# First solve joined to 32 on TensorE instead of VectorE, two gram groups moved into the second chunk's chain, loads one after the other

## The edit

For the first pair the join to 32 is no longer made on VectorE. `UP` transposes half of the inverse, `J1` multiplies by the corner blocks on TensorE, ScalarE copies the product into a block diagonal (`turned`), `J2` multiplies again and VectorE subtracts the result from `xt`, each for 16 of the 32 matrices: those of chunk 0 ahead of its chain, those of chunk 1 inside it. `CR` on ScalarE lays the corner blocks out. The copy `LOW` of the first solve goes to GpSimd. The gram groups `GG` (2, 1) and (3, 1) move from ahead of the solve to behind H2 and H3 of chunk 1, with banks 1 and 4. HY of chunk 0 stands behind H1 of chunk 1. The fillers (matmuls `F` on constant data) become fewer there and three more at the start. Keys and queries are laid out on the host with 16 rows of zeros per half, so that the transfers cover whole rows and three memsets go; and the loads of v, k and the first nine weight units each wait for the one before.

```diff
-        spare = bank[0], bank[2]
+        spare, second = (bank[0], bank[2]), (bank[1], bank[4])
+        j_bank = bank[6:8], (bank[0], bank[2])
...
+        marks = sb("marks", [P, 4])
+        turned = g_sb[:].rearrange("p a (u i) -> p (a u) i", i=2 * SB)
+        upright = prod[:].rearrange("p b x -> p (b x)")[:, 0:SB * BB].rearrange("p (u c) -> p u c", c=BB)
...
+        corner = y_sb[:].rearrange("p w (two i) -> p (w two) i", two=2)
...
-        seq += [("LT", 1, 0), ("LT", 1, 1), ("LV", 0), ("LV", 1), ("LK", 1)] + [("WL", n) for n in range(RG)] + [("VS", 0), ("VS", 1)]
-        seq += [("F", 3)] * 9 + [("SQ", 0), ("KS", 0), ("SQ", 1), ("KS", 1), ("KN", 0), ("KI", 0)]
+        seq += [("LT", 1, 0), ("LT", 1, 1), ("LV", 0), ("LV", 1), ("LK", 1)] + [("WL", n) for n in range(RG)]
+        seq += [("F", 3)] * 12 + [("SQ", 0), ("KS", 0), ("SQ", 1), ("KS", 1), ("KN", 0), ("KI", 0)]
         seq += [("GK", 0), ("GE", 0, 0), ("GE", 0, 1), ("DG0", 0), ("GK", 1), ("GE", 1, 0), ("GE", 1, 1), ("DG0", 1), ("IN", 0)]
-        seq += [("GQ", 0), ("GQ", 1), ("GC",), ("LOW", 0, EB), ("GG", 2, 0), ("LOW", 0, BB), ("GG", 3, 0), ("GG", 2, 1), ("GG", 3, 1)]
-        for n in range(4, 15):
-            seq += [("F", 3, R16 + n)] * 2
-        for n in range(1, ROWS + 1):
-            seq += [("ROW", 0, n)]
-        seq += [("XT", 0)] + [("F", 3, ROWS)] * 3
+        seq += [("CR",), ("GQ", 0), ("GQ", 1), ("GC",)]
+        seq += [("GG", 2, 0), ("GG", 3, 0)]
+        for n in range(1, R16 + 1):
+            seq += [("ROW", 0, n)] + [("F", 3, n)] * {R8 + 3: 2, R16: 2}.get(n, 0)
+            if n == R8:
+                seq.append(("LOW", 0, EB))
+        seq += [("VS", 0), ("VS", 1), ("UP",), ("J1", 0), ("F", 3, R16), ("XT", 0), ("J2", 0), ("F", 3, R16)]
 
         seq += [("PT", 0, 0, 0), ("PT", 0, 1, 0)]
-        beside0 = {(0, "H2"): [("PT", 0, 1, 1), ("SQ", 2)], (0, "H3"): [("KS", 2)], (0, "HY"): [("XL", 0, 0, T)],
-                   (1, "H1"): [("PT", 1, 0, 0), ("WS", 0)], (1, "H2"): [("PT", 1, 1, 0), ("WS", 1), ("SQ", 3)],
-                   (1, "H3"): [("PT", 1, 1, 1), ("WS", 2)], (1, "H4"): [("KS", 3), ("KN", 1), ("WS", 3), ("WT", 0), ("WT", 1)]}
-        for c, kinds in enumerate((("H2", "H3", "H4", "HS", "HY"), ("H1", "H2", "H3", "H4", "HY", "HS"))):
-            for kind in kinds:
-                seq += [(kind, c)] + [("F", 0, 1)] * (3 * (kind not in ("HS", "HY"))) + beside0.get((c, kind), [])
+        beside0 = {(0, "H2"): [("PT", 0, 1, 1), ("SQ", 2)], (0, "H3"): [("KS", 2)],
+                   (0, "H4"): [("J1", 1)], (0, "HS"): [("J2", 1)], (0, "HY"): [("XL", 0, 0, T)],
+                   (1, "H1"): [("PT", 1, 0, 0), ("WS", 0)], (1, "H2"): [("GG", 2, 1), ("PT", 1, 1, 0), ("WS", 1), ("SQ", 3)],
+                   (1, "H3"): [("GG", 3, 1), ("PT", 1, 1, 1), ("WS", 2)], (1, "H4"): [("KS", 3), ("KN", 1), ("WS", 3), ("WT", 0), ("WT", 1)]}
+        fill0 = {(0, "H2"): 2, (0, "H3"): 2, (0, "H4"): 1, (0, "HS"): 1, (1, "H4"): 2}
+        for st in ([(kind, 0) for kind in ("H2", "H3", "H4", "HS")] + [("H1", 1), ("HY", 0)]
+                   + [(kind, 1) for kind in ("H2", "H3", "H4", "HY", "HS")]):
+            kind, c = st
+            seq += [st] + beside0.get((c, kind), []) + [("F", 0 if c else 3, R16)] * fill0.get((c, kind), 0)
 
         seq += [("LV", 2), ("LV", 3), ("WT", 2)] + [(kind, 0, kc) for kind in ("XP", "XE", "XS") for kc in range(KC)]
...
-            if st[0] == "GG" and st[1] == 3:
+            if st[0] == "GG" and st[1] < 4 and st != ("GG", 2, 0):
...
         def load_kq(queue, p, e):
-            queue.dma_start(kqz(p)[LOW[0], e, 0:4], kq[p, e, 0].rearrange("d s (w t) -> d s w t", t=T)).then_inc(kq_ld[p % 2], 16)
-            queue.dma_start(kqz(p)[LOW[1], e, 0:3], kq[p, e, 1, :, 0:3].rearrange("d s (w t) -> d s w t", t=T)).then_inc(kq_ld[p % 2], 16)
-            queue.dma_start(kqz(p)[LOW[1], e, 4], kq[p, e, 1, :, 3].rearrange("d (w t) -> d w t", t=T)).then_inc(kq_ld[p % 2], 16)
+            queue.dma_start(kqz(p)[BOTH, e, 0:3], kq[p, e, BOTH, 0:3].rearrange("d s (w t) -> d s w t", t=T)).then_inc(kq_ld[p % 2], 16)
+            for h, rows in enumerate(HALVES):
+                queue.dma_start(kqz(p)[rows, e, 3 + h], kq[p, e, rows, 3].rearrange("d (w t) -> d w t", t=T)).then_inc(kq_ld[p % 2], 16)
...
-                    if p >= 2:
+                    if p == 1:
+                        sp.wait_ge(v_ld[1], 16)
+                    else:
                         for hf in range(2):
...
-                    if c == 2:
+                    if c == 1:
+                        sp.wait_ge(kq_ld[1], 96)
+                    elif c == 2:
...
-                    if n >= RG:
+                    if n == 0:
+                        sp.wait_ge(k_ld[1], 16)
+                    elif n < RG:
+                        sp.wait_ge(w_ld[n - 1], 16)
+                    else:
...
-                    if c == 3:
-                        if g:
-
-                            pe.wait_ge(sp_free, 2)
+                    if p == 1 and g:
+                        if c == 2:
+                            pe.wait_ge(pt0_ok, 3)
+                        else:
+                            pe.wait_ge(sp_free, 4)
+                        bk, filled = second, (sp_full, sp_full)
+                    elif c == 3:
                         bk, filled = spare, (sp_full, sp_full)
                     else:
                         bk, filled = in_banks(*st), full
@@ -544,9 +570,33 @@
...
+                elif kind == "J1":
+                    c = st[1]
+                    if c == 0:
+                        for hf in range(2):
+                            pe.wait_ge(*is_free(hf, "GG", 2, 0))
+                        pe.wait_ge(corner_ok, 1)
+                        pe.wait_ge(up_ok, 1)
+                    else:
+                        pe.wait_ge(sp_free, 2)
+                    for n in range(c * U, c * U + U):
+                        for rows in HALVES:
+                            mm = pe.matmul(j_bank[c][0][rows, n * BB:n * BB + BB], corner[rows, n], upright[rows, n], start=True, stop=True)
+                    mm.then_inc(j1_full, 1)
+                elif kind == "J2":
+                    c = st[1]
+                    pe.wait_ge(j1_ok, c + 1)
+                    if c:
+                        pe.wait_ge(sp_free, 2)
+                    else:
+                        pe.wait_ge(xh16_ok, 1)
+                    for n in range(c * U, c * U + U):
+                        for rows in HALVES:
+                            mm = pe.matmul(j_bank[c][1][rows, n * BB:n * BB + BB], turned[rows, n], xt[rows, n, BB:SB], start=True, stop=True)
+                    mm.then_inc(j2_full, 1)
                 elif kind == "H1":
                     c = st[1]
                     p, e = divmod(c, 2)
...
+                        if c < 2:
+                            pe.wait_ge(join_ok, c + 1)
...
+                        pe.wait_ge(join_ok, 2)
...
+                    pe.wait_ge(sp_free, 6)
...
+                elif kind == "CR":
+
+                    act.wait_ge(dg_ok, 2)
+                    act.wait_ge(dgp_ok, 1)
+                    act.wait_ge(dgv_ok, 1)
+                    act.wait_ge(blank, 1)
+                    act.wait_ge(mk_ld, 16)
+                    for i in range(2):
+                        ins = act.activation(corner[:, :, SB * i + BB:SB * i + SB], dgc[:, :, BB:SB], ACT.Copy, scale=marks[:, i:i + 1])
+                    ins.then_inc(corner_ok, 1)
+                elif kind == "J1":
+                    c = st[1]
+                    act.wait_ge(j1_full, c + 1)
+                    act.wait_ge(vinit, 4)
+                    src = j_bank[c][0][:, c * U * BB:c * U * BB + U * BB].rearrange("p (u c) -> p u c", c=BB)
+                    for i in range(2):
+                        ins = act.activation(turned[:, c * U:c * U + U, SB * i:SB * i + BB], src, ACT.Copy, scale=marks[:, 2 + i:3 + i])
+                    ins.then_inc(j1_ok, 1)
                 elif kind == "DG0":
...
+                        if g:
+                            act.wait_ge(sp_full, 2 * c - 2 + hf + 1)
+                        elif c == 3:
+                            act.wait_ge(sp_full, hf + 1)
...
+                        bk = (second if g else spare if c == 3 else att)[hf][:, :].rearrange("p (w i t) -> p w i t", i=2, t=T)
...
+                        ins.then_inc(sp_free if g or c == 3 else free[hf], 1)
...
+                elif kind == "UP":
+
+                    dve.wait_ge(solve, R16 + 1)
+                    dve.transpose(upright.rearrange("p u c -> p c u"), inv[:, 0:BB].rearrange("p c r -> p c r")).then_inc(up_ok, 1)
+                elif kind == "XT" and st[1] == 0:
+                    for rows in (slice(BB, SB), slice(0, BB)):
+                        ins = dve.transpose(xt[:, :, rows].rearrange("p n r -> p r n"), inv[:, :, rows].rearrange("p c r -> p r c"))
+                        if rows.start:
+                            ins.then_inc(xh16_ok, 1)
```

(100 more changed lines are left out.)

## The program it belongs to

```python
B, H, S, D = 4, 8, 768, 48
k_n = k / (norm(k, axis=-1) + 1e-6)
state = zeros((B, H, D, D))
for t in range(S):
    y[:, :, t] = einsum('bhd,bhde->bhe', q[:, :, t], state)
    v_old = einsum('bhde,bhd->bhe', state, k_n[:, :, t])
    state += beta_t * einsum('bhd,bhe->bhde', k_n[:, :, t], v[:, :, t] - v_old)
x = y as (3072, 384)
x = (x @ w_a * (x @ w_b)) @ w_out            # d_ff 1536
h = x @ w_in                                 # d_ff 2048
out = (max(h, 0) + alpha * min(h, 0)) @ moe2_w_out
```

## Baseline

| | |
|---|---|
| time, median of 3 runs | 1011.48 us (1010.95 to 1012.0) |
| the profiled execution: time, span | 1011.05 us, 1009.2 us |
| TensorE, VectorE, ScalarE, GpSimd busy | 98%, 55%, 37%, 11% |
| granted TensorE clock, mean | 0.998 of full speed |
| chain that ended last, by engine | PE 95%, DVE 3%, issue 1%, DMA 1% |
| first matmul of the feed forward layers starts at | 67.72 us |
| first H2 starts at | 42.31 us |
| a ScalarE copy of 128x256 out of PSUM (L809) | 0.37 us |

### Profiler output for the unedited kernel

How to read it: one execution, slowest core, us unless ns; L and a number is a source line. 1 busy time by engine, 2 the same in 40 slices (tenths; PEclk the granted TensorE clock), 3 DMA queues, 4 the chain that set the end, 5 groups by cost and what they waited for, 6 DMA issues and landing times.

```text
span 1009.2 us, 23146 instructions
## 1 busy us (share of the span) xinstructions
PE 986.9 (98%) x9823; PEld 828.3 (82%) x9823; DVE 557.7 (55%) x883; ACT 374.1 (37%) x698; POOL 111.3 (11%) x109
## 2 busy tenths in 40 slices
PE   5899999999999999999999999999999999999998
PEld 4468878897888898888888788889788888888898
DVE  7869764565765444676344495445477443322433
ACT  3345345552324342324343322434132433312433
POOL 4125554450000010000001000001000000000000
PEclk9999999999999999999999999999999999999999
DMA  9248889788965566875557786457666456766662
GB/s 219 77 147 284 287 277 286 246 289 261 268 188 158 168 204 202 233 228 173 160 161 234 210 249 182 153 160 219 192 185 188 142 158 196 225 191 193 192 191 80
DMA packets 88117, 203.34 MB, mean 201 GB/s; under 512 B 11568, under 2 KB 31152, under 8 KB 87536
## 3 DMA queue, kind: packets, MB, share of 16 engines
q1 hardware_dynamic: 87584, 201.56, 65.9%
q10 hardware_dynamic: 432, 0.30, 0.1%
HBM read 166.04 MB, written 31.46 MB: 196 GB/s over the span
## 4 chain that ended last, share of the span: by engine, by line
PE 95%; DVE 3%; issue 1%; DMA 1%; ACT 0%; SPq 0%; POOL 0%; DVEq 0%; POOLq 0%
PE bank L477 29%; PE bank L478 28%; PE bank L479 28%; PE bank L535 2%; PE bank L639 1%; PE bank L560 1%; PE bank L585 1%; PE bank L604 1%; PE bank L591 1%; PE bank L588 1%; PE bank L633 1%; PE bank L636 1%; DMA kq<-in_kq_dram 1%; PE bank L516 0%; PE bank L505 0%
## 5 line engine op out<-in xcount | busy, mean ns | idle before, releaser
L882 ACT CAST g_hi<-g_sb 128x512 fp32r<-128x512 f32 x168 | 104.2, 620 | 243.0 <-DVE g_sb L1161 152.8
L477 PE MATMUL bank<-x_hi,w_two 128*128 128x512 f32 x432 | 169.8, 393 | 0.0
L478 PE MATMUL bank<-x_lo,w_two 128*128 128x512 f32 x432 | 168.5, 390 | 0.0
L479 PE MATMUL bank<-x_hi,w_two 128*128 128x512 f32 x432 | 168.2, 389 | 0.0
L1166 DVE SCALAR_TENSOR_TENSOR g_sb<-f_sb,neg_alpha,e_sb 128x512 f32<-128x512 f32 x96 | 75.7, 789 | 165.4 <-ACT f_sb L877 165.3
L1172 DVE TENSOR_TENSOR g_lo<-g_sb,g_hi 128x512 fp32r<-128x512 f32 x168 | 121.2, 721 | 68.2 <-ACT g_hi L882 67.9
L477 PE MATMUL bank<-w_two,g_hi 128*128 128x384 f32 x384 | 130.8, 341 | 0.0
L479 PE MATMUL bank<-w_two,g_lo 128*128 128x384 f32 x384 | 128.8, 335 | 0.0
L478 PE MATMUL bank<-w_two,g_hi 128*128 128x384 f32 x384 | 128.6, 335 | 0.0
L1161 DVE TENSOR_TENSOR g_sb<-e_sb,bank 128x512 f32<-128x512 f32 x72 | 49.4, 686 | 137.3 <-PE bank L479 137.0
L477 PE MATMUL bank<-m_hi,w_two 128*128 128x512 f32 x288 | 115.8, 402 | 0.0
(11 more groups left out here) (126 smaller groups left out, 1360.2 us busy)
## 6 DMA issues: line engine op xcount, KB each, us to landing
w_two<-split_scratch SPq DMA_DIRECT2D x340, 384.0 KB, 3.5
split_scratch<-w_two SPq DMA_DIRECT2D x68, 384.0 KB, 4.5
v_raw<-in_v_dram SPq DMA_DIRECT2D x12, 384.0 KB, 4.3
out_dram<-o_sb SPq DMA_DIRECT2D x23, 192.0 KB, 3.7
kq<-in_kq_dram SPq DMA_DIRECT2D x10, 384.0 KB, 5.8
k_raw<-in_kr_dram SPq DMA_DIRECT2D x5, 768.0 KB, 6.7
w_ring<-in_win_dram SPq DMA_DIRECT2D x16, 192.0 KB, 4.3
w_ring<-in_wout_dram SPq DMA_DIRECT2D x16, 192.0 KB, 4.4
```

What stands on the lines that cost most here:

```text
L477: pe.matmul(dst, lhs_hi, rhs_hi, start=start, stop=False)
L478: pe.matmul(dst, lhs_hi, rhs_lo, start=False, stop=False)
L479: return pe.matmul(dst, lhs_lo, rhs_hi, start=False, stop=stop)
L882: act.copy(g_hi[:, j % GR], g_sb[:, j % GR]).then_inc(gh_ok, 1)
```

## A guess before measuring

It took TensorE as the limit from the first feed forward matmul on. The sum was 1011.5 - 11.0 + 1.9 = 1002.4 us, with 0.6 added for the transfers: 1003.0 us, 8 in 10 between 1000.8 and 1006.5.

## Measured

Slower: a run takes 0.59% more time than it did.

| | before | after |
|---|---|---|
| median (runs) | 1011.96 us (12) | 1017.13 us (12) |
| lowest to highest | 1009.8 to 1012.77 us | 1012.59 to 1025.78 us |
| ratio of after to before, of the means | | 1.0059 (95%: 1.0039 to 1.0079) |
| profiled execution: time, span | 1011.05, 1009.2 us | 1019.22, 1017.3 us |
| H2 of chunk 0 starts | 42.31 us | 34.34 us |

The kernel became slower, by 5.2 us in the medians. The profiled execution of after lies 2.1 us above its median; its trace shows which stages take longer, and the medians show how much a change is worth.

A forecast was written before the change was run, and what follows sets the result against it.

The forecast's parts named there:

- What bounds the kernel: From the first feed forward matmul TensorE is the limit; a microsecond won or lost before it moves the end one for one.
- The gain of the join: Ahead of chunk 0's chain, 4.8 us replace 15.9 us on VectorE and GpSimd; H2 starts at 31.3 us, 11.0 earlier.
- J1 and J2: In the new join, each takes 0.9 us, J1's being the time that as many matmuls of H3 and H4 take.
- The cost inside the chains: Net loss of 1.9 us, from the moved gram groups and HY of chunk 0, less what fewer fillers give back.
- The moved gram groups: In chunk 1's chain, the group behind H2 adds about 1.0 us and the one behind H3 adds 0.7 us.
- the fewer of them: Fewer fillers in chunk 0 give 0.3 us back.
- The transfers: Weights come one at a time and the first tile's input stands behind them in SyncE's order; 0.6 us added.
- the way to a slower kernel: Nine chained weight loads delay the input's transfer, the first tile starts after 68 us, about 1013 us; slower had chance 0.03.

The follow-up runs named there:

- the shifted kernels: The changed kernel with 160 instructions more at its start, 1013.96 us, and the kernel before with 158 more, 1016.86 us.
- the first experiments: Four runs: the changed kernel with more fillers (1017.71 us), loads not chained (1016.03 us), or thinned gram groups (1012.88 us); the kernel before with few fillers (1019.33 us).

## Afterwards

### Why the prediction was wrong

The forecast was 1003.0 us (1000.8 to 1006.5), faster with a chance of 0.94. The kernel took 1017.13 us, ratio 1.0059.

**What bounds the kernel: right in the main.** The forecast took TensorE as the limit from the first feed forward matmul on, so that a microsecond ahead of it moves the end one for one. In the profiled executions that matmul came 4.86 us late and the end 8.1 us. The other 3.2 us fell in the attention work of chunk 3 between the feed forward matmuls, which the forecast had taken as unchanged: TensorE stopped there for 1.7 us, and its clock was at half behind the stop.

**The gain of the join: the mechanism right, the size wrong.** Forecast: H2 of chunk 0 11.0 us earlier. Measured: 7.97 us, at 34.34 us instead of 42.31. The term that was too small is that of J1 and J2, the two groups of 64 matmuls of the new join, put at 0.9 us each like H3 and H4, which have as many matmuls. J1 took 2.2 us and J2 3.0. With 64x64 weights 64 such matmuls took 2.0 us at full clock and 3.0 to 3.6 us at or mostly at half clock. The number of matmuls alone did not give their price.

**The cost inside the chains: wrong, and the step that turned the sign.** Forecast: 1.9 us more from H2 of chunk 0 to the first tile. Measured: 12.8 us more. J1 and J2 of chunk 1 had no term, as if they fitted into gaps of chunk 0; they took 1.97 and 2.05 us in the chain. The moved gram groups were put at 1.7 us together, by a row in which a pair takes 3.69 us. That row ran at half clock, as the same one does in the changed kernel (3.69 us, granted clock 0.50). In the chain one took 1.03 us, and the longer way from H2 to HY of chunk 1 (2.6 us) was mostly two stops (2.1 us). Most of the 12.8 came from two things that were in no term: five stops of TensorE, 5.0 us, and three steps that ran slowly ahead of the first tile (HY, HS and XP), 3.8 us.

**Main cause: TensorE stops at the ends of 256 instruction pieces of its own program, and the change put such ends into the chains.** A stop here is idle time in the middle of a group of matmuls, or right behind one, that no semaphore explains. TensorE's 20,651 instructions come in 80 transfers of 256 instructions each, and every stop named here ended at instruction 193 of such a piece, once the few filler records that the traces of the shifted kernels lack are counted. The changed kernel's profiled execution has five such stops between H2 of chunk 0 and the first tile, 5.0 us together, and one of 1.7 us at 194 us; the kernel before has none in those stretches. That the place in the stream sets the time was tested on both kernels. The kernel before, with 158 instructions more at its start and the same work, took 1016.86 us instead of 1010.98: 5.9 us, more than the 5.2 us that the change lost. Its trace shows stops of 0.7, 1.1 and 3.5 us ahead of the first tile and one of 0.7 us behind it, and the first tile came 6.5 us late. So the time of the kernel before rested on where the ends happened to lie. The changed kernel, with 160 instructions more at its start, took 1013.96 us instead of 1017.13; over the kernel before measured beside each, that is 3.0 us instead of 5.2. There the first tile came at about the same time (72.36 us against 72.58) and the gain lies behind it: the stop at 194 us and the half clock after it were gone (3.4 us in the profiled executions). How much of the median loss the five stops ahead of the first tile make is therefore read from one execution's chain and not from a run without them. That the change made the stream denser, so that a piece is used up before the next has come, would be an easy reason, but it isn't shown: from H2 of chunk 0 to the first tile TensorE passed 62 instructions in a microsecond before and 51 after, stops counted in.

**Second cause: the half clock.** The fillers were taken as a cost on the chain, and the fewer of them as 0.3 us gained. They also hold the clock. In the changed kernel it was 0.50 from 65 to 70 us, and XP, the step that builds the first tile's input, took 5.03 us instead of 2.89. In the kernel before, with the fillers cut in much the same way and the later work put back to its old place in the stream, the time was 1014.03 us, 3.1 more, with no such stop in the chains and HY of chunk 1 at 1.88 us instead of 1.11. Stops and clock go together: a stop of 3.5 us was followed by XP at 3.76 us, and the stop of 1.7 us at 194 us by a granted clock of 0.50. The Trainium skill ("TensorE: Matmul & The Clock Gate", section on HAM oscillation) tells of idle gaps that bring the clock down again and again in a running kernel. The trace agrees in that: ahead of the first tile of the changed kernel the granted clock was at 0.50 in four separate stretches, though no gap of TensorE between 52 and 62 us, ahead of the last of them, was longer than 1.3 us. Adding fillers to the changed kernel did not mend its median (1017.71 us), so how the loss divides between the two is not settled to the microsecond.

**The transfers: not the way to the loss.** 0.6 us were added for loads that wait for one another, and the way to a slower kernel was seen in them: the first tile's input would arrive late. It did not; XP and the first tile followed HS without a wait for a transfer. With the loads not chained the changed kernel took 1016.03 us, 1.1 us less, which is no clear difference, and TensorE still stopped. The forecast named the wrong danger.

**The moved gram groups.** With three quarters of their products left out the changed kernel took 1012.88 us, 4.3 less, but all later work then stood 96 instructions earlier. With the work behind them put back at its place it took 1013.89 us. Their own 1.03 us in the chain cannot make 3 to 4 us; how much they cost by where the pieces end was not separated.

What stays open: why the transfer of a piece begins earlier or later, why the stop at one and the same place of the stream took 1.7 us in one kernel and 0.4 us in another, and how much of the run to run spread of the changed kernel (1012.59 to 1025.78 us) is the phase of the clock.

### What to carry to other kernels

Where an engine stops in the middle of a group with no semaphore to wait for, number its instructions: if the stops share a rest by 256, the program's own supply is the limit. Here nearly all such stops stood in rows of small matmuls. Before a small change of a kernel with such stretches is judged, shift the program by some cheap instructions at the start and see how far the time moves by that alone: here 3 to 6 us. Fillers in a chain that waits more than it computes hold the clock, and taking them out is a change of its own, worth 3.1 us here.

### What the runs showed of the hardware

- Where TensorE clearly stopped behind 28 us, at instruction 193 of a piece of 256, it took 0.4 to 3.5 us; the longest fell in a stretch with 208 GB/s of other transfers. In the kernel before one of 5.8 us had stood all along in the second gram product GQ, at instruction 449, on the chain ahead of the solve. The transfer of its piece began at 17.41 us, 2.7 us after TensorE had stopped:

```profile
14.71 5.80 issue
20.51 1.56 PE bank L516 x43
```

- A granted clock of 1.00 at the start of a trace need not be one. The windows of the kernel before show 1.00 from 0 us on, but its first nine fillers took 4.02 us, 447 ns each, and the weight loads of ten fillers behind 35 us followed each other within 2.04 us. The records of the grant began later, at 35.1 us. So the mean clocks of the two profiled executions, 0.998 and 0.980, are further apart than the kernels are: of the seventeen executions of before beside the first experiments thirteen had 0.985 to 0.988.

```profile
2.60 4.02 PE L549 MATMUL bank<-warm 128*128 128x512 bf16 x9 [2.60 <-DVE inv L909]
```

- With 64x64 weights and 16 columns, 64 matmul records took 2.0 us at full clock; with 32x32 weights and 48 columns they took 0.9 us.
